# Unread products in TensorE's first wait, and three small GpSimd steps of the start moved to VectorE

**Profiler page.** The page is one execution under the profiler, slowest core; times in us unless marked ns, Lnnn a source line. Parts: engine busy times, 40 slices in busy tenths (PEclk is TensorE's granted clock), DMA queues, the critical chain, the costliest instruction groups (busy, mean ns, idle before and its releaser), DMA issues.

```text
span 1150.2 us, 32110 instructions
## 1 busy us (share of the span) xinstructions
PE 1126.9 (98%) x12848; PEld 1031.2 (90%) x12848; DVE 921.6 (80%) x1463; ACT 885.1 (77%) x1517; POOL 807.4 (70%) x368
## 2 busy tenths in 40 slices
PE   4999999999999999999999999999999999999998
PEld 3788999999999999999999999999999999999997
DVE  7887878787877878878888787878778888787776
ACT  5677878777787777777777777777787777777775
POOL 8988766678666688666787666786666887667410
PEclk9999999999999999999999999999999999999999
DMA  7232123332123221133321133221222211331100
GB/s 226 79 94 73 51 67 93 93 93 66 38 83 93 93 88 58 41 93 93 93 72 53 61 93 93 93 66 41 80 93 93 92 62 33 93 93 55 56 15 15
DMA packets 60759, 88.04 MB, mean 77 GB/s; under 512 B 7208, under 2 KB 40484, under 8 KB 60704
## 3 DMA queue, kind: packets, MB, share of 16 engines
q1 hardware_dynamic: 60704, 87.43, 24.9%
HBM read 62.63 MB, written 24.77 MB: 76 GB/s over the span
## 4 chain that ended last, share of the span: by engine, by line
PE 93%; DVE 4%; ACT 1%; POOL 1%; issue 0%; DMA 0%; DVEq 0%
PE acc L930 48%; PE slot L915 45%; DVE g_lo L843 1%; POOL xt_lo L510 1%; DVE slot L837 1%; DVE slot L831 0%; POOL prod L481 0%; ACT em L679 0%; DVE em L826 0%; ACT em L674 0%; ACT g_hi L691 0%; DMA wg<-in_weight_gen_dram 0%; ACT em L684 0%; DVE wout L790 0%; DVE acc L760 0%
## 5 line engine op out<-in xcount | busy, mean ns | idle before, releaser
L930 PE MATMUL acc<-wout,g_hi 64*128 64x384 f32 x4096 | 545.9, 343 | 4.3 <-ACT g_hi L691 4.1
L930 PE MATMUL acc<-wout,g_lo 64*128 64x192 f32 x4096 | 375.6, 260 | 0.8 <-DVE g_lo L843 0.4
L930 PEld LDWEIGHTS acc<-wout,g_lo 64*128 64x128 f32 x4096 | 372.8, 184 | 3.8 <-DVE g_lo L843 2.7
L930 PEld LDWEIGHTS acc<-wout,g_hi 64*128 64x128 f32 x4096 | 333.3, 187 | 23.6 <-issue 2.7
L843 DVE TENSOR_TENSOR g_lo<-slot,g_hi 128x512 fp32r<-128x512 f32 x512 | 343.9, 688 | 4.9
L691 ACT ACTIVATE g_hi<-slot 128x512 fp32r<-128x512 f32 x512 | 305.2, 596 | 52.9 <-DVE slot L837 26.6
L674 ACT ACTIVATE em<-slot 128x512 f32<-128x512 f32 x352 | 209.1, 594 | 150.5 <-PE slot L915 150.4
L837 DVE SCALAR_TENSOR_TENSOR slot<-em,slot 128x512 f32<-128x512 f32 x352 | 245.0, 696 | 89.7 <-ACT em L684 89.6
L510 POOL TENSOR_TENSOR xt_lo<-x_raw,xt 128x512 fp32r<-128x512 f32 x93 | 118.7, 1290 | 280.1 <-ACT xt L667 280.1
L471 POOL TENSOR_TENSOR prod<-xwin,probs 128x5376 f32<-128x5376 f32 (+2 forms) x34 | 297.5, 8754 | 5.6 <-POOL probs L466 5.0
L684 ACT ACTIVATE em<-em 128x512 f32<-128x512 f32 x352 | 222.7, 633 | 11.2
(11 more groups left out here) (56 smaller groups left out, 406.3 us busy)
## 6 DMA issues: line engine op xcount, KB each, us to landing
xwin<-in_x_dram SPq DMA_DIRECT2D x29, 960.0 KB, 5.6
x_raw<-turned_dram SPq DMA_DIRECT2D x186, 128.0 KB, 2.6
out_dram<-outs SPq DMA_DIRECT2D x32, 384.0 KB, 2.6
turned_dram<-turned SPq DMA_DIRECT2D x124, 96.0 KB, 4.2
wg<-in_weight_gen_dram SPq DMA_DIRECT2D x32, 112.0 KB, 2.5
xwin<-in_x_dram SPq DMA_DIRECT2D x2, 768.0 KB, 4.1
win_raw<-in_moe_w_in_dram SPq DMA_DIRECT2D x24, 64.0 KB, 3.3
wout_raw<-in_moe_w_out_dram SPq DMA_DIRECT2D x4, 384.0 KB, 4.7
```

The lines of the kernel that those rows point to most:

```text
L930: last = pe.matmul(acc[t][:, cols], g[rows, f % GBUFS, chunk(t)], wout[rows, f, 0:cols.stop - cols.start], start=(f == 0 and g is g_hi and ...
```

**Old kernel.**

| what | value |
|---|---|
| median of three runs (lowest, highest) | 1152.27 us (1150.4, 1152.35) |
| profiled execution, its span | 1151.96 us, 1150.2 us |
| busy share PE, DVE, ACT, POOL | 98%, 80%, 77%, 70% |
| chain that ended last | PE 93%, DVE 4%, ACT 1%, POOL 1% |
| PE's waits before its first products | 12.4 us, for first_mixed |
| PE's later waits | g_hi 4.1 us in 3, xt 1.3, g_lo 0.4, xt_lo 0.2 |
| ACT g_hi, one of 128x512 | 596 ns |
| ACT idle ahead of xt of tiles 2 and 3 | 1.17 us, for TensorE |
| POOL between 30.26 and 44.18 us: probs - wmax, wsum + eps, mixed | 1.28, 0.98, 2.46 us |
| 18 PE products of 512 columns at full clock | 2.1 us |

**Computes.**

```python
# x [4, 4096, 192], weight_gen [4, 4096, 8, 7]; w_in [192, 2048], w_out [2048, 192]; all float32
w = np.exp(weight_gen - np.max(weight_gen, axis=-1, keepdims=True))
w = w / (np.sum(w, axis=-1, keepdims=True) + 1e-09)
x_pad = np.concatenate([np.zeros((B, 6, D)), x], axis=1)
x_unf = x_pad[:, idx, :].reshape(B, S, K, H, group)       # idx: 7 rows that end at the token
mixed = np.einsum('bshk,bskhg->bshg', w, x_unf).reshape(B * S, D)
h = mixed @ w_in
g = np.where(h > 0.0, h, np.exp(np.minimum(h, 0.0)) - 1.0)
out = g @ w_out
```

**Patch.** TensorE runs ten pairs of 512-column products into acc[0] and acc[1] ahead of its first wait for g_hi; the real products that follow begin with start=True and overwrite them. VectorE makes block 2's subtraction of the maximum, its addition of eps, and block 1's last sum, which GpSimd made before. In block 0 pairs 4 and 5 are no longer low first. ScalarE splits the second quarter of w_out ahead of xt of tiles 2 and 3 instead of behind pair 0, and makes the copies of block 1's xt within pair 7 instead of behind pair 6.

```diff
--- before.py
+++ after.py
@@ -67,6 +67,7 @@
     ADDS = 4
     LOWS = PAIRS // 2 + 1
     EMS = 2 * PAIRS - LOWS
+    FEWER = PAIRS // 2 - 2
 
     class Block:
 
@@ -74,6 +75,7 @@
         def __init__(self, pair, parity):
             self.pair, self.parity = pair, parity
             self.first = isinstance(pair, int) and pair == 0 and parity == 0
+            self.second = isinstance(pair, int) and pair == 0 and parity == 1
             self.has_old = not (isinstance(pair, int) and 2 * pair + parity < 3)
             self.last = isinstance(pair, int) and pair == BLOCKS // 2 - 1
             self.has_next = not (self.last and parity == 1)
@@ -204,9 +206,9 @@
 
         WIN_PARTS = [slice(a, a + d_ff // 8) for a in range(0, d_ff // 2, d_ff // 8)]
         WOUT_PARTS = [slice(a, a + CHUNKS // 4) for a in range(0, CHUNKS, CHUNKS // 4)]
-        SPLIT_AT = {0: ("out", 1), 1: ("in", 2), 2: ("out", 2), 3: ("in", 3), 4: ("out", 3)}
-        LOW_AT = {m + 1 if m < PAIRS // 2 else m + 2: part for m, part in SPLIT_AT.items()}
-        SPLITS = [("in", 0), ("in", 1), ("out", 0)] + [SPLIT_AT[m] for m in sorted(SPLIT_AT)]
+        SPLIT_AT = {1: ("in", 2), 2: ("out", 2), 3: ("in", 3), 4: ("out", 3)}
+        LOW_AT = {1: ("out", 1), 2: ("in", 2), 3: ("out", 2), 4: ("in", 3), 6: ("out", 3)}
+        SPLITS = [("in", 0), ("in", 1), ("out", 0), ("out", 1)] + [SPLIT_AT[m] for m in sorted(SPLIT_AT)]
 
         def split_of(kind, a):
 
@@ -223,19 +225,19 @@
 
         def ems(b, m):
 
-            return b.count(EMS, sum(1 if low_first(k) else 2 for k in range(m)))
+            return b.count(EMS, (0 if b.first else FEWER) + sum(1 if low_first(b, k) else 2 for k in range(m)))
 
         def lows(b, m):
 
-            return b.count(LOWS, sum(1 for k in range(m) if low_first(k)))
+            return b.count(LOWS, (0 if b.first else -FEWER) + sum(1 for k in range(m) if low_first(b, k)))
 
         def place(b, f):
 
-            return b.count(CHUNKS, (f ^ 1 if low_first(f // 2) else f) + 1)
-
-        def low_first(m):
-
-            return m == 0 or m >= PAIRS // 2
+            return b.count(CHUNKS, (f ^ 1 if low_first(b, f // 2) else f) + 1)
+
+        def low_first(b, m):
+
+            return m == 0 or m >= (PAIRS - 2 if b.first else PAIRS // 2)
 
         def softs(b, k):
 
@@ -247,7 +249,7 @@
 
         def copies_at(b):
 
-            return {6: (0, PIECES)} if b.first else {5: (0, PIECES)} if number(b) == 1 else {4: (0, 1), 5: (1, PIECES)}
+            return {5: (0, PIECES)} if number(b) == 1 else {4: (0, 1), 5: (1, PIECES)}
 
         LAST_ROW = {t: BLOCKS * STEPS - n for t, n in {2: 3, 0: 2, 3: 1, 1: 0}.items()}
 
@@ -277,6 +279,7 @@
         REACH_PARTS = ((1, 1 + parts_per_batch // 2), (1 + parts_per_batch // 2, parts_per_batch))
         VECTOR_TILES = 2
         VMIX = 8
+        UNREAD = 10
         BANK_TAPS = 4
         half = kernel // 2
         assert kernel == 7
@@ -490,6 +493,8 @@
                 nc.gpsimd.tensor_tensor(one, one, prod[:, 1, first_tile * d_model:], ALU.add).then_inc(s_add, 1)
                 nc.gpsimd.tensor_tensor(two, two, prod[:, 2 * half, first_tile * d_model:],
                                         ALU.add).then_inc(s_add, 1)
+                if b.second:
+                    return
                 pool.wait_ge(s_add, b.count(ADDS, 3))
                 if b.has_old:
 
@@ -544,10 +549,10 @@
 
             def sums(b, pieces=1):
 
-                if b.has_next:
+                if b.has_next and not b.second:
                     shifted(following(b))
                 pair_sums(b, pieces=pieces)
-                if b.has_next:
+                if b.has_next and not b.second:
                     guarded(following(b))
                 last_sums(b)
                 if b.has_next:
@@ -656,6 +661,7 @@
             first_exp(1)
             hi_half("out", 0)
             mirror("out", 0)
+            hi_half("out", 1)
             for t in range(VECTOR_TILES, TILES):
                 hi_of_tile(t)
 
@@ -680,7 +686,7 @@
 
             def less_one(b, f):
 
-                act.wait_ge(s_exp, b.count(CHUNKS, f + 1 if not low_first(f // 2) else f + 2))
+                act.wait_ge(s_exp, b.count(CHUNKS, f + 1 if not low_first(b, f // 2) else f + 2))
                 nc.scalar.activation(em[:, f % 2, :], em[:, f % 2, :], ACT.Copy, bias=-1.0).then_inc(s_em, 1)
 
             def high(b, f):
@@ -695,8 +701,10 @@
                 for m in range(PAIRS):
                     one, two = 2 * m, 2 * m + 1
                     exponential(b, one)
-                    if low_first(m):
+                    if low_first(b, m):
                         exponential_of_low(b, two)
+                        if b.first and m == PAIRS - 1:
+                            high_parts(b, range(PIECES))
                         less_one(b, one)
                         high(b, two)
                         high(b, one)
@@ -710,7 +718,7 @@
                         hi_half(*SPLIT_AT[m])
                     if ("exp", m) in softmax:
                         softmax_exp(ahead(b, softmax["exp", m]))
-                    if b.has_next and m in copies_at(b):
+                    if b.has_next and not b.first and m in copies_at(b):
                         high_parts(b, range(*copies_at(b)[m]))
 
             unrolled_blocks(body)
@@ -805,9 +813,24 @@
             for t in range(VECTOR_TILES, TILES):
                 lo_of_tile(t)
 
+            def shift_of_third(b):
+
+                dve.wait_ge(s_vsoft, softs(b, 1))
+                nc.vector.tensor_tensor(rows(probs[:, b.parity, :]), rows(wg[:, b.parity, :]), spread(wmax[:], kernel),
+                                        ALU.subtract).then_inc(s_psoft, 1)
+
+            def guard_of_third(b):
+
+                dve.wait_ge(s_vsoft, softs(b, 2))
+                nc.vector.tensor_tensor(wsum[:], wsum[:], eps[:], ALU.add).then_inc(s_psoft, 1)
+
             def turn(b):
 
                 n = 1 - b.parity
+                if b.first:
+                    dve.wait_ge(s_add, 2 * ADDS - 1)
+                    nc.vector.tensor_tensor(mixed[:, n, :, :].rearrange("p t d -> p (t d)"), prod[:, 0, :], prod[:, 2, :],
+                                            ALU.add).then_inc(s_add, 1)
                 dve.wait_ge(s_add, b.count(ADDS, 2 * ADDS))
                 ge(dve, s_gone, b.count(16 * QUADS))
                 nc.vector.transpose(turned[:].rearrange("p c (t i) -> p c t i", t=TILES),
@@ -850,7 +873,12 @@
                 def softmax_step(name, m):
 
                     if (name, m) in softmax:
-                        softmax_vector(ahead(b, softmax[name, m]), ("max", "sum", "rec").index(name))
+                        later = ahead(b, softmax[name, m])
+                        softmax_vector(later, ("max", "sum", "rec").index(name))
+                        if number(later) == 2 and name == "max":
+                            shift_of_third(later)
+                        if number(later) == 2 and name == "sum":
+                            guard_of_third(later)
 
                 for m in range(PAIRS):
                     one, two = 2 * m, 2 * m + 1
@@ -934,10 +962,17 @@
                         if n == 3:
                             last.then_inc(s_row, 1)
 
+            def unread_products(times):
+
+                for _ in range(times):
+                    for h, rows in enumerate(HALVES):
+                        pe.matmul(acc[h], win_hi[rows, 0, chunk(0)], xt[rows, 0, 0, :], start=True, stop=True)
+
             def second_products(b, m):
 
                 rows = 2 * TILES * m - TILES
                 if m == 0 and b.first:
+                    unread_products(UNREAD)
                     pe.wait_ge(s_ghi, 2)
                     tiles_of(b, 0, EVEN[0], 0)
                     tiles_of(b, 0, EVEN[1], 2)
```

**Outcome.** The edit hardly moved the run time (+0.35%).

The changed kernel takes 1156.11 us (median of 6 runs, 1154.31 to 1157.0) against 1152.28 us before in the same comparison: a ratio of 1.0035, 95% interval 1.0024 to 1.0045. It is 3.8 us slower. The profiled execution has a span of 1155.1 us against 1150.2, so it shows 4.9 us.

The account below looks back on a forecast made before the run. TensorE was taken to bound most of the kernel, with ScalarE, VectorE and GpSimd holding up the first 60 us. Gains 3.3 + 1.0 - 2.3 = 2.0 us, 0.2 us added for waits near pair 6: 1150.1 us, range 1148.0 to 1152.0.

Parts of the forecast that it names:

- The clock was expected to stay full: Block 0, first wait for g_hi: twenty unread products, about 2.3 us, fill TensorE's wait and avoid half clock; minus 3.3 us.
- GpSimd is freed of 4.7 us: Block 0: GpSimd is freed of about 4.7 us, so it should be waiting for ScalarE's copies; no separate term in the sum.
- Pairs 4 and 5 in their new form: Block 0: skipping the VectorE minimum returns the 0.70 us wait before pair 4 and some 0.3 us behind; minus 1.0 us.
- The late copies: End of block 0: copies of block 1's xt move behind pair 7's two exponentials, delaying xt_lo; plus 2.3 us.
- The way to slower that I named: Block 0: early split waits for its load, late copies hold back pair 7's g_hi; 1155 us, slower given 0.06.

**Why the prediction was wrong.**

The forecast was 1150.1 us, 2.2 us faster, with a range to 1152.0 us; measured were 1156.1 us, 3.8 us slower. The main cause is the work that the change moves from GpSimd to VectorE, and within it the subtraction of block 2's maximum, which brings back 3.2 of the 3.8 us when GpSimd makes it again. With the three moved steps given back to GpSimd and all else of the change kept, the kernel took 1151.9 us; with the subtraction alone given back, 1152.9 us; with the three steps moved alone in the kernel before, 1155.4 us.

**The step that failed: the moved steps were taken for a relief of GpSimd and given no price on VectorE.** VectorE does the subtraction behind pair 0 and then splits a quarter of w_out, both ahead of the ELU that g_hi of pair 1 waits for. In the changed kernel they took 1.14 and 2.18 us; in the version with the subtraction given back this split took 1.57 us and TensorE had no wait here, as it had none before the change. So the subtraction put some 1.7 us more ahead of this ELU (1.14 of its own, 0.6 of a slower split), and TensorE waited 1.40 us for g_hi. (In the kernel before, where TensorE came later to pair 1, the split took 1.02 us.) With w_out's split put back behind pair 0, so that TensorE came there sooner, it waited 2.26 us. VectorE's busy share of 80% looks like room, but at this place its order decides: what stands in it ahead of pair 1 delays TensorE. With the three steps alone in the kernel before, the delay showed two pairs later: eps took 1.35 us and the split behind it 2.64 us, TensorE waited 2.23 us for g_hi of pair 3, and its clock was 0.50 for some 3 us behind that. Four of the eleven runs of that version were near the old time, at 1152.5 to 1153.3 us, so the loss there doesn't come in every execution.

**Moved work changed which of VectorE's splits were slow.** This also had no place in the forecast. The weight split reads two tensors in SBUF. In the changed kernel it took 0.95 us at 40.77 us, where GpSimd stood idle, and 2.18, 2.25 and 2.59 us beside GpSimd's sums and products; the ELU, which reads one tensor in SBUF and one in PSUM, took 0.70 us in either case. The Trainium skill's page "SBUF — State Buffer", section "Who interferes with whom", says that a VectorE instruction with two SBUF inputs contends with a GpSimd instruction that reads SBUF, and this trace agrees (0.95 against 2.59 us). The delay also moves what overlaps: with the subtraction on GpSimd the split of w_in after pair 1 took 1.32 us at 30.95 us, with it on VectorE 2.25 us at 35.06 us, in the middle of the sums of 30.18 to 36.5 us. The splits aren't slower as a whole for it: all five took 8.9 us in the changed kernel and 9.3 us with the subtraction given back, where the third took 2.23 us instead of 0.95. What counted is that the first one, ahead of pair 1, was among the slow ones. That GpSimd is what stretches a split is read from what overlaps in the traces; no run changed GpSimd's work alone.

**The clock was expected to stay full (3.3 us back).** The unread products took the 2.3 us that they were forecast to take (26.28 to 28.57 us), and by themselves they keep the clock: added alone to the kernel before, the granted clock was 1.00 from 20 to 42 us. In the changed kernel it fell twice, once behind a wait of 2.69 us ahead of tiles 2 and 3, before the unread products were reached, and once behind the 1.40 us wait before pair 1 (0.50 at 37 to 38 us). In that second stretch the eighteen products of pair 3 took 3.5 us (36.69 to 40.19) instead of 2.1, so 1.4 us went there; with the wait of 1.40 us that is 2.8 us of the loss. The first stretch did not carry it: with the early split put back the wait of 2.69 us and the half clock behind it were gone, and the kernel still took 1156.3 us. And even with a full clock the 3.3 us don't come through: alone, the unread products brought TensorE 1.6 us forward at pair 4, 1.2 us in block 1, and no difference that was resolved in the time (1151.4 us, ratio 0.9989 to 1.0007), and at the end of block 0 it waited 0.73 us for xt_lo, with GpSimd's products and xt_lo back to back.

**"GpSimd is freed of 4.7 us" is wrong in its sign.** It lost the work and then stood idle 4.43 us for VectorE's reciprocal and 3.92 us for VectorE's last sum, which has its place only at pair 5; its products of block 2 started at 50.31 us instead of 44.84. This was a second limit beside the first, and not the one that set the time here: with the last sum alone given back they started at 46.02 us, yet the kernel still took 1155.1 us, as xt_lo then waited 3.74 us for ScalarE's copies.

**Pairs 4 and 5 in their new form: right in kind, given back behind.** The forecast was 1.0 us. The 0.70 us wait before pair 4 is gone, and with the three steps back on GpSimd TensorE was 3.0 us ahead at pair 7 (49.94 against 52.91 us), 1.3 us more than with the unread products alone. All of it was lost by block 1's pair 1 (63.70 against 63.58): a weight split of 2.76 us ahead of pair 6 and 1.71 us of waiting for its g_hi, then 0.56 us for the copies and 0.73 us for xt_lo, where the kernel before waited 0.88, 0 and 0.18 us. The new form was not tried by itself, so its share of the 1.3 us is read from the traces and not shown.

**The late copies (forecast: 2.3 us lost)** were, as far as the runs can tell, hidden for the most part in the changed kernel: put back alone, the kernel took 1155.5 us, 0.6 us less than the changed kernel, which isn't resolved, because with them put back GpSimd's products ended only as xt_lo began. What they cost with the three steps back on GpSimd, where those products ended in time, no run tried.

**The way to slower that I named** was the early split waiting for its load, together with late copies. The wait was in the profile (2.78 us on ScalarE). But with this split put back the kernel took 1156.3 us, and moved alone in the kernel before it took 1152.4 us, and the copies put back took 1155.5 us. So this way was named with nearly the right time, 1155 us, by luck: its mechanism isn't what made the kernel slower, and the moved steps stood in no named rival. What isn't settled is how the remaining 0.7 us of the version with the subtraction put back divides between eps, last sum, copies and weight split.

**What to carry to other kernels.**

Before a step is moved to a less busy engine, find its new place in that engine's order and ask which instruction stands next behind it and who waits for that: a subtraction of 1.14 us ahead of the ELU cost about 3 us here, by the wait and the half clock behind it, and the busy share didn't show it. A step with two SBUF inputs, moved between GpSimd and VectorE, also changes what overlaps with what: price the neighbours at the slowest row that the trace has for them. Filling a wait of TensorE to keep its clock pays only if nothing behind it makes a new wait; look at what limits the next stage first.

**What the runs showed of the hardware that I had not expected.**

- The same VectorE weight split of 128x768 with two SBUF inputs took 0.89 to 2.76 us in these runs, and the overlaps suggest that GpSimd's work beside it makes the difference; the addition of eps on 128x32 took 0.24 us in the changed kernel, 1.35 us with the three steps alone and 1.75 us with the early split put back. GpSimd's side varies too: its addition of eps took 0.98 us in the kernel before and 0.26 us in the version with the three steps put back.
- Waits of TensorE of like length were followed by half clock or not. Behind waits of 1.37, 1.40 and 2.26 us before pair 1, and of 2.23 us before pair 3, the granted clock was 0.50 for some 3 us, and it fell only 0.5 to 2 us after work had begun again; behind the 2.51 us in the kernel before it fell 0.2 us ahead of the work. Behind a wait of 1.21 us before pair 1 (the copies put back) it stayed at 1.00, as it did behind waits of 1.20 to 1.71 us before pair 6 in five runs. The wait's length alone doesn't tell it.
- The load of w_out's second quarter held ScalarE up for 2.78 us in the profiled run of the changed kernel and moved tiles 2 and 3 to 22.52 us. In the other five traces with the split at this place it held ScalarE up for 1.50 us (the copies put back, tiles 2 and 3 at 21.44 us), 0.53 us, or not at all, with tiles 2 and 3 at 20.45 to 21.05 us.
